# The low part of w1's last 64 rows: from pairs of half-high matmuls to a fifth full-height term

**Trace summary.** The page is one execution under the profiler, slowest core; times in us unless marked ns, Lnnn a source line. Parts: engine busy times, 40 slices in busy tenths (PEclk is TensorE's granted clock), DMA queues, the critical chain, the costliest instruction groups (busy, mean ns, idle before and its releaser), DMA issues.

```text
span 1112.2 us, 32074 instructions
## 1 busy us (share of the span) xinstructions
PE 1057.5 (95%) x8598; PEld 997.1 (90%) x8599; DVE 707.4 (64%) x2266; ACT 529.4 (48%) x1190; POOL 389.1 (35%) x434
## 2 busy tenths in 40 slices
PE   7887777899999999999999999999999999999996
PEld 6666667899999999999989999999999999999996
DVE  0555674787888888788855565655656555555554
ACT  2455542344444444444445454544545455454443
POOL 3577773232323333333232232232323232232222
PEclk9999989899999999999999999999999999999999
DMA  8855235343434344334343443434444343323332
GB/s 229 260 171 167 78 101 157 96 90 78 89 79 99 83 95 105 79 92 93 81 124 68 90 109 73 125 74 98 102 101 97 68 117 81 67 64 64 60 64 45
DMA packets 251806, 111.65 MB, mean 100 GB/s; under 512 B 170442, under 2 KB 246078, under 8 KB 251784
## 3 DMA queue, kind: packets, MB, share of 16 engines
q1 hardware_dynamic: 208976, 61.07, 26.6%
q0 software_dynamic: 15456, 30.77, 7.9%
q10 hardware_dynamic: 27352, 19.56, 6.6%
HBM read 78.96 MB, written 34.28 MB: 102 GB/s over the span
## 4 chain that ended last, share of the span: by engine, by line
PE 82%; issue 4%; POOL 3%; DVE 3%; SPq 3%; DMA 3%; ACT 1%; POOLq 0%; DVEq 0%; ACTq 0%
PE bank L1223 32%; PE bank L1237 26%; PE bank L1244 12%; PE bank L1214 5%; POOL buckets L465 3%; PE bank L1192 2%; PE bank L1191 1%; ACT rows L569 1%; PE bank L1075 1%; DMA buckets<-rows,slot_i 1%; SPq L237 1%; PE bank L1151 1%; PE bank L1180 1%; SPq L332 1%; PE bank L1181 1%
## 5 line engine op out<-in xcount | busy, mean ns | idle before, releaser
L1237 PE MATMUL bank<-w,hh 128*128 128x384 f32 x1504 | 449.2, 361 | 0.0
L1244 PE MATMUL bank<-w,hl 128*128 128x192 f32 x1504 | 367.7, 255 | 0.0
L913 DVE SCALAR_TENSOR_TENSOR hl<-bank,hh 128x512 fp32r<-128x512 f32 x376 | 255.7, 689 | 124.3 <-ACT hh L633 121.4
L633 ACT ACTIVATE hh<-bank 128x512 fp32r<-128x512 f32 x376 | 224.1, 599 | 165.7 <-PE bank L1223 160.2
L1244 PEld LDWEIGHTS bank<-w,hl 128*128 128x128 f32 x1504 | 285.9, 191 | 0.0
L1237 PEld LDWEIGHTS bank<-w,hh 128*128 128x128 f32 x1504 | 283.2, 188 | 0.9
L490 POOL DMA_INDIRECT out<-y_rows,out_i x120 | 117.6, 980 | 390.4 <-DVE out_i L990 348.6
L1223 PE MATMUL bank<-xAh,w1h 128*128 128x256 f32 x752 | 223.9, 298 | 0.0
L1223 PE MATMUL bank<-xAh,w1l 128*128 128x256 f32 x752 | 210.9, 280 | 0.0
L1223 PE MATMUL bank<-xB,w1h 128*128 128x256 f32 x752 | 210.3, 280 | 0.0
L1223 PE MATMUL bank<-xAl,w1h 128*128 128x256 f32 x752 | 209.8, 279 | 0.0
(11 more groups left out here) (160 smaller groups left out, 1403.7 us busy)
## 6 DMA issues: line engine op xcount, KB each, us to landing
xkeep<-buckets ACTq DMA_DIRECT2D x94, 196.0 KB, 2.7
xblocks<-buckets SPq DMA_DIRECT2D x570, 32.0 KB
xwin<-x SPq DMA_DIRECT2D x16, 672.0 KB
raw<-w_all SPq DMA_DIRECT2D x56, 192.0 KB
raw<-w_all SPq DMA_DIRECT2D x56, 128.0 KB
raw<-w_all SPq DMA_DIRECT2D x112, 64.0 KB
buckets<-filler POOLq DMA_DIRECT2D x14, 196.0 KB, 3.3
out<-y_rows,out_i POOLq DMA_INDIRECT x120
```

Of the source, the lines that this page charges most:

```text
L633: nc.scalar.activation(hh[:, 2 * c:2 * c + 2, :].rearrange("p c t -> p (c t)"), bank[c][:], ACT.Relu).then_inc(s["h_high"], 1)
L913: nc.vector.scalar_tensor_tensor(hl[:, 2 * c:2 * c + 2, :].rearrange("p c t -> p (c t)"), bank[c][:], 0.0, h, ALU.max, ALU.subtract).then_ ...
L1237: return nc.tensor.matmul(bank[Y[h]][:, 0:2 * D], hh[:, j, t], w2[:, par, j, :, :].rearrange("p a d -> p (a d)"), start=(j == 0), stop=(j ...
L1244: last = nc.tensor.matmul(bank[Y[h]][:, 0:D], hl[:, j, t], w2[:, par, j, 0, :], start=False, stop=False)
```

**Starting point.**

| what | before |
|---|---|
| time, median of 3 runs | 1114.07 us (1112.88 to 1114.27) |
| the profiled execution: own time, span | 1113.89 us, 1112.2 us |
| mean granted clock of TensorE | 0.984 |
| TensorE matmuls, busy | 1057.5 us, 95% of the span, 8598 instructions |
| VectorE, ScalarE, GpSimd busy | 707.4, 529.4, 389.1 us |
| chain that ended last, by engine | PE 82%, issue 4%, POOL 3%, DVE 3% |
| chain that ended last, by line | L1223 32%, L1237 26%, L1244 12%, L1214 5% |

**Task.**

```python
h = np.maximum(x[mask] @ w1[e], 0.0)      # [n, 192] @ [192, 1024]
ye = h @ w2[e]                            # [n, 1024] @ [1024, 192]
out[mask] = gate_w[mask, None] * eom[mask, e, None] * ye   # second mixture
```

**Change tried.** The eight half-high matmuls that open each tile's first layer go, two of them at a time on the upper and the lower 64 rows, as does `xC` with its ScalarE copy. Each of the eight chunks of 128 hidden units gets a fifth term instead, the whole height of `w1l` (index 1) with `xB`, so that the low part of w1 now also meets the low part of x. The first term of a chunk now starts its accumulation.

```diff
-        xB, xC = (sb(n, [128, T], F32R) for n in ("xB", "xC"))
+        xB = sb("xB", [128, T], F32R)
...
-            prime(act, mix_sems[1]["x_high"], 3)
+            prime(act, mix_sems[1]["x_high"], 2)
...
                 nc.scalar.copy(xB[0:64, :], xT[0:64, 1, :]).then_inc(s["x_high"], 1)
-                nc.scalar.copy(xC[64:128, :], xT[0:64, 1, :]).then_inc(s["x_high"], 1)
...
-                dve.wait_ge(s["x_high"], n * 3 + 3)
+                dve.wait_ge(s["x_high"], n * 2 + 2)
...
                 def first_layer(par, s, between):
-                    for c in range(0, PAIRS, 2):
-                        for u in range(2):
-                            for rows_at in range(2):
-                                k0, at = slice(rows_at * 64, rows_at * 64 + 64), 2 * (c + rows_at) + u
-                                nc.tensor.matmul(bank[c + rows_at][:, u * T:(u + 1) * T],
-                                                 w1l[k0, par, 1, at * 128:(at + 1) * 128], (xB, xC)[rows_at][k0, :],
-                                                 start=(u == 0), stop=False, skip_group_check=True)
                     for c in range(PAIRS):
                         for u in range(2):
...
-                            terms = ((w1h, 0, xAh), (w1h, 0, xAl), (w1l, 0, xAh), (w1h, 1, xB))
+                            terms = ((w1h, 0, xAh), (w1h, 0, xAl), (w1l, 0, xAh), (w1h, 1, xB), (w1l, 1, xB))
                             for i, (w, half_, xs) in enumerate(terms):
-                                last = nc.tensor.matmul(o, w[:, par, half_, f], xs[:], start=False,
-                                                        stop=(i == 3), skip_group_check=True)
+                                last = nc.tensor.matmul(o, w[:, par, half_, f], xs[:], start=(i == 0),
+                                                        stop=(i == 4))
```

**Effect.** New time over old: 1.0059, so slower.

| what | before | after |
|---|---|---|
| median of the runs | 1112.31 us (10 runs, 1110.95 to 1114.27) | 1119.0 us (9 runs, 1115.86 to 1121.2) |
| ratio, 95% interval | 1 | 1.0059 (1.0048 to 1.0071) |
| the profiled execution: own time, span | 1113.89, 1112.2 us | 1120.49, 1118.8 us |
| mean granted clock of TensorE | 0.984 | 0.983 |
| TensorE matmuls, busy | 1057.5 us | 1066.6 us |

The kernel became 0.6% slower, 6.7 us by the medians. ScalarE lost 45 us of work and nothing of that shows in the time.

A forecast was written before the change was run, and what follows sets the result against it. The prediction took TensorE to bound the kernel: from 1114 us, 0.065 us more per tile over 94 tiles, some 6 us, plus 1 us for part of the loop's end, gave 1121 us, range 1116 to 1139 us.

The forecast's parts named there:

- The main cause: Tile loop: TensorE's matmuls, hardly waiting for another engine, bound the kernel, so TensorE's own time per tile counts.
- The sum: Join of second layer and next first layer: 1.18 us becomes 1.24 to 1.25, 0.065 us more per tile, some 6 us.
- the open point: Way into the half-high block: whether its gap is the height change's cost, held likelier, or the loop's end and wait.
- the other reading: Way in: the gap is the loop's end and wait; 18.4 us idle stays, change costs about 24 us, 1138 us.
- The microsecond that was added for a part of the loop's end: Way into the first layer: 1 us added in case part of the gap there is the loop's end and wait.
- ScalarE's copy off the path: Tile loop: ScalarE's saved copy of xC and VectorE's earlier start lie off the path.
- The way to no slowdown: Seams cost some 0.07 us per tile more in pipeline refill; time stays at 1114 us; chance of within 0.2%: 0.12.

**Why the prediction was right.**

A step is the distance from one matmul's start to the next; a seam is the time beyond the usual steps where TensorE changes between full-height (128 rows) and half-high (64 rows) matmuls.

**The main cause, shown.** TensorE sets the time of the tile loop in both kernels, and in each tile the change exchanges two seams for four steps of TensorE. Four pairs of half-high matmuls cost four steps, eight full-height matmuls cost eight, and a step is 0.117 us: 0.47 us more a tile. With half-high matmuls left in but unpaired, so that eight steps stood in place of four and both seams remained, the kernel took 1156.7 us against 1112.46, 44.2 us more. Against that, a change from full to half height and back costs about 0.40 us in the trace. With one more such change in each tile, and no more matmuls, the kernel took 1147.69 us, 35.2 us more. The change pays the first and saves the second: 44.2 - 35.2 = 9 us from these two kernels, each run once, 94 tiles of 0.062 us or 6 us from the traces, and 6.7 us measured. Runs of one kernel spread over 4 us, so the 9 us and the 6.7 us do not contradict each other.

**The sum.** The prediction put the first layer's opening at 0.065 us more per tile, from seams and steady steps read in the trace of the kernel before. Measured were 9.185 and 9.247 us a tile, 0.062 us. This term was right. The forecast of 1121 us starts from 1114.07 us, the median of three runs; ten runs gave 1112.31. As a difference it said 7 us, and 6.7 us were measured.

**The seams belong to the change of height, not to the end of the loop.** This was the open point, with 24 us and 1138 us on the other reading: the idle time that the trace of the kernel before puts ahead of the half-high block, 18.4 us in 94 tiles, would then have stayed. It is nearly all idle time of the weight loads (17.9 us, 93 times), and with the block it went: the first layer's weight loads now wait 1.6 us, three times, for no releaser that the trace names. The first matmul of a tile starts 0.19 us after the last one of the tile before, so the loop's end and the wait for the next input cost nothing that shows in nearly every tile. In the middle of a layer, where no loop ends, the seams of an added half-high block are as large as at the join: steps of 0.21, 0.23, 0.21 and 0.22 us where 0.117 us is steady. That the way out already showed the same gap as the way in, without a loop's end, was the right hint.

The Trainium skill says in TensorEngine Tiling (Array Packing), under Key Properties, that changing the tiling mode drains TensorE. The trace agrees: before, the first half-high matmul's weights were loaded only as it started (both at 708.48 us), and after, without the change of height, they were loaded 0.17 us ahead (712.24 and 712.41 us); the price was about 0.2 us on the way in and 0.2 us on the way out.

**The microsecond that was added for a part of the loop's end.** Its reason was wrong: the way in costs nothing by itself. That something of this size is there all the same is luck: seven tiles of the first mixture, where a tile also holds transposes and routing, took about 1.5 us more in all after the change. In three of them TensorE's transposes follow late on VectorE's last write into their input. Two first layers start 0.39 and 0.27 us late, and the cause of that is open.

**ScalarE's copy off the path.** Right: with the copy alone put back into the changed kernel the time was 1119.25 us against 1119.0 us.

**The way to no slowdown**, that the seams cost another 0.07 us a tile in the pipeline's refill beyond what the starts show, did not come: from the second step after a seam on the distance is 0.117 us, and the starts showed the whole price.

**What to carry to other kernels.**

Read what a matmul costs from the distance between starts in steady flow, and look at the steps on both sides of every change of the array's height: here a block of half-high matmuls saved 0.47 us by its pairs and lost 0.40 us at its seams. Such a block pays when it is long enough for the pairs to earn the seams, here from four pairs on (0.40 / 0.117 is 3.4). Cut in two blocks of two pairs it loses, 1147.69 us against 1119.0 us without any. When a view sums the idle time before a line, ask whether it is that of the matmuls or of the weight loads. Before a term is costed by leaving it out, see how close the other engines are behind: here 88 us of TensorE's steps gave back 54.6 us.

**What the runs showed of the hardware.**

A half-high float32r matmul of 256 columns alone has the same step as a full-height one, 0.118 us from 44.2 us over 376 more of them. In this kernel half of the array's height saves no time by itself; only two row groups at a time do.

The seam is the same whether one row group or two worked before it, and whether it follows a 384-wide or a 256-wide matmul: 0.09 to 0.11 us over the usual step before the first matmul of the new height, and as much again before the second. It costs the same in both directions.

The long second step is not the mark of a change of height alone. Where a first layer of the changed kernel starts late, with no change of height (369.56 us, 0.58 us after the matmul before it), its weights are loaded only at 369.56 too, and the next step is again 0.22 us. What the two places share is a weight load that does not run ahead of its matmul.

A loop's end on TensorE with a wait that is already met left no gap in most tiles: 0.19 us from 712.22 to 712.41, the distance that these matmuls keep inside the layer too.
